# Attention weighed in bursts of three key tiles, with two of six probability copies on VectorE

### Which function is being tuned?

```python
mask = q_bucket[:, :, :, None] == k_bucket[:, :, None, :]
scores = scale * np.matmul(q, k.transpose(0, 1, 3, 2))
scores = np.where(mask, scores, -1000000000.0)
scores = scores - np.max(scores, axis=-1, keepdims=True)
attn = np.exp(scores)
attn = attn / (np.sum(attn, axis=-1, keepdims=True) + 1e-09)
return np.matmul(attn, v).astype(np.float32)
```

### Which lines change?

Weighing moves from two key tiles after slots 1, 3, 5 to three key tiles after slots 2, 5. The turned probabilities of query tiles 0 and 3 of each head are copied by VectorE, ahead of that slot's row maximum; ScalarE copies the other four. TensorE's waits for a copy follow whoever makes it.

```diff
+        def copied_by_dve(i):
+            return i % 3 == 0
+
+        def dve_copies(i):
+            return i // 3 + 1
+
+        def act_copies(i):
+            return i + 1 - dve_copies(i)
...
-                copy_probs(i)
+                if not copied_by_dve(i):
+                    copy_probs(i)
...
+            def copy_probs(i):
+
+                g, t = i // T, i % T
+                dve.wait_ge(p_turned, i + 1)
+                if g >= 2:
+                    dve.wait_ge(pv_done, g - 1)
+                ve.tensor_copy(turned[g % 2][:, :, t * P:(t + 1) * P],
+                               unit("P", i)[:, 0:S].rearrange("p (k q) -> p k q", q=P)).then_inc(p_by_dve, 1)
...
                     norm(piece[1])
+                if copied_by_dve(T * h + s):
+                    copy_probs(T * h + s)
                 if T * h + s + LEAD < T * G:
                     row_max(T * h + s + LEAD)
...
                     if was == "P":
-                        pe.wait_ge(p_by_act, j + 1)
+                        pe.wait_ge(*((p_by_dve, dve_copies(j)) if copied_by_dve(j) else (p_by_act, act_copies(j))))
...
                 if k == 0:
-                    pe.wait_ge(p_by_act, T * (g + 1))
+                    pe.wait_ge(p_by_act, act_copies(T * g + T - 1))
+                    pe.wait_ge(p_by_dve, dve_copies(T * g + T - 1))
...
                     scores(i + LEAD)
-                if h >= 1 and s % 2 == 1:
-                    weigh(h - 1, s - 1)
-                    weigh(h - 1, s)
+                if h >= 1 and s % 3 == 2:
+                    for k in range(s - 2, s + 1):
+                        weigh(h - 1, k)
```

More of the change, by code:

```diff
@@ L241, in build_program @@
         (t_done, t_copied, hi_done, lo_done, hashed, bits_done, bits_scaled, keys_done, max_done, shifted, exp_done,
-         p_turned, p_by_act, pv_done, o_copied, o_turned, den_done, rden_done, normed) = sems(
+         p_turned, p_by_act, p_by_dve, pv_done, o_copied, o_turned, den_done, rden_done, normed) = sems(
             "t_done t_copied hi_done lo_done hashed bits_done bits_scaled keys_done max_done shifted exp_done "
-            "p_turned p_by_act pv_done o_copied o_turned den_done rden_done normed")
+            "p_turned p_by_act p_by_dve pv_done o_copied o_turned den_done rden_done normed")
         w_in_in, wo_in = sems("w_in_in0 w_in_in1 w_in_in2 w_in_in3"), sems("wo_in0 wo_in1 wo_in2 wo_in3")
```

### Where does the old version spend its time?

The page is one execution under the profiler, slowest core; times in us unless marked ns, Lnnn a source line. Parts: engine busy times, 40 slices in busy tenths (PEclk is TensorE's granted clock), DMA queues, the critical chain, the costliest instruction groups (busy, mean ns, idle before and its releaser), DMA issues.

```text
span 467.0 us, 7328 instructions
## 1 busy us (share of the span) xinstructions
PE 439.9 (94%) x2631; PEld 300.1 (64%) x2631; DVE 286.4 (61%) x515; ACT 312.1 (67%) x471; POOL 119.0 (25%) x91
## 2 busy tenths in 40 slices
PE   5579999999999999999999889986999899999997
PEld 3457666666667666666666332235888788878885
DVE  6564755646656556555663451149999877777761
ACT  5678688787887877878783210067887777777761
POOL 2050404013040040400000000012444555545552
PEclk9999999999999999999999899998999999999999
DMA  6796967688676895868628589994000200010002
GB/s 151 165 216 136 190 140 148 127 319 216 138 168 141 309 252 123 265 138 274 233 82 333 208 306 396 386 387 148 0 0 1 90 2 0 0 57 33 0 1 90
DMA packets 50675, 74.38 MB, mean 159 GB/s; under 512 B 24798, under 2 KB 27718, under 8 KB 50590
## 3 DMA queue, kind: packets, MB, share of 16 engines
q1 hardware_dynamic: 50354, 73.57, 54.4%
q10 hardware_dynamic: 288, 0.39, 0.2%
HBM read 51.45 MB, written 3.15 MB: 117 GB/s over the span
## 4 chain that ended last, share of the span: by engine, by line
PE 75%; DVE 13%; ACT 6%; issue 4%; SPq 1%; DMA 1%; DVEq 0%; ACTq 0%
PE unit L352 31%; PE o_acc L352 24%; PE unit L1126 13%; DVE fu L993 3%; DVE fe L985 2%; DVE nmax L834 2%; PE o_acc L1086 2%; ACT fr L746 2%; ACT fr L748 1%; DVE g L1004 1%; PE unit L1198 1%; DVE wo_lo L972 1%; PE o_acc L1154 1%; SPq L384 1%; DMA op<-cuts 1%
## 5 line engine op out<-in xcount | busy, mean ns | idle before, releaser
L834 DVE TENSOR_REDUCE nmax<-unit 128x1 f32<-128x768 f32 x96 | 91.7, 956 | 81.4 <-PE unit L352 80.5
L644 ACT ACTIVATE probs<-unit,shift,keep 128x768 f32<-128x768 f32 x96 | 95.5, 994 | 50.0 <-DVE shift L837 49.9
L352 PE MATMUL unit<-op 128*128 128x512 f32 (+1 forms) x384 | 91.5, 360 | 2.1 <-DMA op<-cuts 2.1
L1126 PEld LDWEIGHTS unit<-ident,probs 128*128 128x128 f32 x576 | 62.6, 140 | 39.7 <-ACT probs L644 24.6
L1126 PE MATMUL unit<-ident,probs 128*128 128x128 f32 x576 | 81.7, 278 | 6.2 <-ACT probs L644 5.9
L653 ACT COPY turned<-unit 128x768 f32<-128x768 f32 x96 | 76.5, 797 | 0.3 <-PE unit L1126 0.3
L352 PE MATMUL o_acc<-turned,vn 128*64 128x384 f32 x384 | 71.9, 498 | 0.0
L609 POOL TENSOR_TENSOR g_lo<-g,g_hi 128x1024 fp32r<-128x1024 f32 x18 | 55.8, 3098 | 48.5 <-ACT g_hi L739 48.5
L352 PEld LDWEIGHTS unit<-op 128*128 128x128 f32 x384 | 58.2, 189 | 11.5 <-issue 6.7
L544 POOL TENSOR_SCALAR cuts<-qk_t 128x768 fp32r<-128x768 f32 x14 | 11.6, 834 | 133.3 <-ACT qk_t L636 104.7
L746 ACT ACTIVATE fr<-fu,two 128x1024 f32<-128x1024 f32 x24 | 27.7, 1153 | 22.5 <-DVE fu L993 22.3
(11 more groups left out here) (149 smaller groups left out, 561.4 us busy)
## 6 DMA issues: line engine op xcount, KB each, us to landing
w<-in_moe_w SPq DMA_DIRECT2D x16, 2048.0 KB, 11.3
op<-cuts SPq DMA_DIRECT2D x30, 384.0 KB
op<-cuts SPq DMA_DIRECT2D x32, 192.0 KB
w_in_sb<-in_moe_w_in SPq DMA_DIRECT2D x4, 1024.0 KB, 14.2
wo_raw<-in_moe_w_out SPq DMA_DIRECT2D x4, 1024.0 KB, 14.7
vn<-in_v SPq DMA_DIRECT2D x8, 384.0 KB, 3.2
out_x<-stage SPq DMA_DIRECT2D x12, 256.0 KB, 2.2
qn<-in_q SPq DMA_DIRECT2D x14, 192.0 KB, 4.2
```

Source lines behind the costliest of these rows:

```text
L352: return nc.tensor.matmul(out_, lhsT, rhs, start=start, stop=stop, skip_group_check=True)
L644: sc.activation(probs[i % 3][:, :], unit("S", i)[:, 0:S], ACT.Exp, bias=shift[:, g % 4, t:t + 1], scale=keep[:, g % 4, t:t + 1], accum_out ...
L834: ve.tensor_reduce(nm, unit("S", i)[:, 0:S], AX.X, ALU.max, negate=True).then_inc(max_done, 1)
L1126: ins = nc.tensor.transpose(u[:, f], probs[i % 3][:, f], ident[:, :])
```

### What were the times without the change?

| what | value |
|---|---|
| time, median of 3 (lowest to highest) | 469.53 us (468.77 to 469.94) |
| the profiled execution's own time / its span | 468.95 us / 467.0 us |
| TensorE matmul busy, of the span | 439.9 us (94%) |
| VectorE / ScalarE busy, of the span | 286.4 us (61%) / 312.1 us (67%) |
| TensorE busy in the stretch from 120 to 180 us | 59.90 of 60.00 us |
| VectorE / ScalarE busy in that stretch | 34.67 / 47.36 us |
| granted TensorE clock, mean of the span | 0.993 |

### Did it help?

The kernel now needs 7.3% more time.

The changed kernel takes 503.91 us, median of 4 runs (500.69 to 504.50), against 469.15 us (467.33 to 469.94) for the kernel before on the same chip: 1.0732 times as long, 95% interval 1.0698 to 1.0767, or 34.8 us more.

A forecast was written before the change was run, and what follows sets the result against it. TensorE, working in order, was taken to bound the attention stage. 29 us of standing and copy delay less 2 us for fewer changes gave net +27, less about 1 us of vanished waits: 496 us, range 484 to 508.

The forecast's parts named there:

- The latency is covered by about 2.8 us of other work as it was, and by 1.35 or 1.68 us after the change.: TensorE's work between a tile's scores and their turn: about 2.8 us before; 1.35 us without a burst, 1.68 with side piece.
- The latency is 2.33 us.: Attention stage, from the end of a tile's scores through row maximum to the end of its exponential: 2.33 us.
- VectorE's copy ahead of the row maximum delays it by 0.33 us in three of four half-heads: Slots without a burst before their turn: copy of 1.03 us against 0.70 of scores adds 0.33 us, 0.25 on average.
- 0.73 us of standing: Turns in slots 2 and 5: 2.33 us of latency against 1.6 of cover on average leaves TensorE standing 0.73 us.
- Together 0.98 us, twice in 15 heads, 29 us.: TensorE's standing plus the delay from VectorE's copy: about 0.98 us twice a head in 15 heads, 29 us lost.
- One burst less saves 0.15 us in each head, 2 us.: One change from burst to turn less per head; a turn behind a burst takes 0.80 us, not 0.65: 2 us gained.
- About 1 us of small waits of before vanishes.: Small waits present in the kernel before were expected to vanish, taking about 1 us off the net loss.
- ScalarE's smaller load helps little.: ScalarE loses a third of its copies, which only helps where it, not the chain of latencies, is late.

### Why was the prediction right?

The prediction forecast 496 us, 26 us more than before, within 484 to 508, because TensorE would stand where a burst no longer covers the way from scores to turn; 503.91 us were measured, 34.8 more.

The main cause: with bursts of three key tiles, the scores of the first slot behind each burst have no weighing between them and the turn (the transposes of that tile's probabilities) that needs them two slots later. TensorE then stands 0.88 to 1.36 us twice in each head, for row maximum and exponential, where in the kernel before its list of waits from 60 to 240 us is empty. Moving the bursts alone, with every copy left on ScalarE, took 497.7 us, 28.9 us above the kernel before; moving two of six copies to VectorE alone took 472.3 us, 3.5 us above; both together 503.9 us, 34.8 us above. In the steady stretch the two parts add up: 3.69 and 0.42 us per two heads, 4.15 together. With a row maximum shorter by 0.40 us, every wait was shorter by 0.40 us, and the kernel took 487.5 us.

- *The latency is covered by about 2.8 us of other work as it was, and by 1.35 or 1.68 us after the change.* Right. With one key tile after every slot, so that 1.44 us of weighing or more lies between scores and turn again, and with VectorE's copies in place, there was no wait and the kernel took 476.4 us.
- *The latency is 2.33 us.* Too short. With every copy left on ScalarE, TensorE stands 1.20 us where scores and turn lie 1.35 us apart, so the way is 2.55 us long; where 1.68 us lie between, it stands 0.88, which gives 2.56. What was left out is the end of it, in the changed kernel for example the read of the exponential's sum (it ends at 196.22, 0.09 us after the exponential at 196.13) and the 0.15 us from there to the turn at 196.37. The prediction's 0.73 us of standing is thus 0.96 on average.
- *VectorE's copy ahead of the row maximum delays it by 0.33 us in three of four half-heads (three slots each).* The place and the count were right, and the size was too large: the waits grew by 0.16 us in three of four (1.36 for 1.20, 1.04 for 0.88) and not at all in the fourth, where a side piece between turn and scores gives the copy time. On average that is 0.12 us and not 0.25. The copy's own time, estimated at 1.03 us, was 0.96.
- *Together 0.98 us, twice in 15 heads, 29 us.* The two errors go opposite ways, +0.23 and -0.13 us, so that the sum is nearer than its terms; that much is luck. The mean wait of the steady stretch is 1.08 us, and all 30 waits of the profiled run are 33.5 us. That is 1.1 more than thirty times 1.08: the last heads have no side pieces left, so that waits of 1.36 us stand there in place of 0.88, and the last one, where TensorE has no scores left to make in between, is 2.07.
- *One burst less saves 0.15 us in each head, 2 us.* Right in size, but by the starts of the pieces it is saved in the burst and not, as said, in the turn behind it. Bursts of one, two and three tiles take 0.80, 1.44 and 2.09 us, so each burst has an entry of about 0.15 us. From start to start, the bursts of two heads take 8.65 us in the kernel before (139.31 to 168.81 us) and 8.36 in the changed one (154.64 to 188.29), and the turns, less the waits, 8.18 and 8.17. Six bursts more in two heads, with one key tile after every slot, made 0.93 us (9.58 us, 143.96 to 174.56).
- *About 1 us of small waits of before vanishes.* The list of waits from 60 to 240 us had none to lose. In the same two heads the scores take 10.46 us from start to start in place of 10.29, and the side pieces 2.33 in place of 2.38; why the scores are slower is open. So the 4.15 us of two heads are 4.33 of waits, 0.17 of slower scores, and 0.29 + 0.01 + 0.05 saved; a turn that had to wait costs nothing else that these rows show.
- *ScalarE's smaller load helps little.* Right: taking a third of its copies away with the bursts unmoved made the kernel 3.5 us slower. From 60 to 240 us TensorE had waited for no copy; VectorE's copy only pushes a row maximum back, by which a turn in two heads waits 0.30 us.

In sum the steady stretch gives 4.15 us per two heads, 31 us in 15 heads, and the longer waits of the last heads 1 us more. The 2 to 3 us above that go at least in part with the clock, which the prediction did not have: one of the four runs had a mean granted clock of 0.999 and took 500.69 us, the other three had 0.983 to 0.986 and took 503.9 to 504.5 us. The kernel before took 467.16 to 468.83 us in six runs at 0.996, so at nearly the same clock the change costs about 32 to 33.5 us; what makes the rest was not tried.

TensorE could not help itself by doing the weighing first. The Trainium skill says on its page "TensorE: Matmul & The Clock Gate", section "Step-by-step: what each phase is for", that weight loads may be drawn ahead of running matmuls while the matmuls themselves stay in the order of the program. The trace agrees on the order: in the kernel with bursts of three and all copies on ScalarE, the burst that starts at 95.04 us had nothing left to wait for, and yet TensorE stood 1.20 us before 93.55, behind the turn that comes first in the program.

### What carries over to other kernels?

Where an in-order engine hands work round through others and gets it back, sum what it has to do between each hand-over and each return, slot by slot, and set the longest latency against the smallest of these sums; an even spread of the filler (here one burst in every window of two slots) is worth more than few changes between kinds of work. The mean load says nothing of it: after the change TensorE was busy 88% of the span, VectorE 62% and ScalarE 58%, and the kernel was 7% slower. A link that the chain of waits names (here a copy of 0.96 us that added 0.16 us to a wait) costs only what it adds to the latency; shortening or removing it alone shows how much.

### What did the runs show of the hardware that was not expected?

In the profiled runs the granted clock fell in two short places of the kernel after where the kernel before had 1.00. This is the table of stretches of the kernel after: from and to, us, busy time of PE, PEld, DVE, ACT, POOL, clock, DMA share, GB/s.

```profile
13.00:17.00 4.00, 1.79 (x8) 1.21 (x8) 2.70 (x7) 2.59 (x4) 0.00 (x0) 0.77 1.05 234
17.00:20.00 3.00, 2.89 (x12) 2.73 (x13) 1.04 (x3) 1.08 (x2) 0.00 (x0) 0.50 0.30 71
...
272.00:278.00 6.00, 3.93 (x30) 2.83 (x26) 3.86 (x15) 3.02 (x6) 0.00 (x0) 1.00 0.01 1
278.00:282.00 4.00, 4.00 (x16) 1.51 (x16) 0.00 (x0) 0.81 (x2) 0.00 (x0) 0.57 0.65 209
```

A clock of 0.50 is the 1.2 GHz level, and a turn in that stretch took 1.51 us (at 17.11) against 0.85 (at 17.03 before). At the start TensorE had stood 2.63 and 1.70 us between its first pieces of work (2.06 and 1.86 before); at the end it had stood 1.04 and 2.07 us in the 10 us before the fall, and the nine key tiles that are left then took 7.52 us, 0.84 each, against 5.31 for eight, 0.66 each, before. In the steady stretch, where it stands 0.88 to 1.36 us every 8 us, the clock stayed at 1.00. The kernel before has a fall of its own later, to 0.76 from 260 to 265 us. As one of the four runs of the changed kernel had a mean clock of 0.999, a part of the 34.8 us depends on the run; why the clock fell in these places the rows don't show.
